# Attention in 64-query tiles and half-units, with plain heads' q and k loaded four tokens a row

## The edit

Scores are made for a whole unit at once, one bank for each head ("half-unit"), in tiles of 64 queries: plain tiles have 96 keys, dilated ones 80 (48 queries are used of 64). Two tiles stand above one another in the partitions of a bank. A score matmul contracts over the 64 rows of its own head, and K is stored once. Per batch there are 8 half-units in place of 14 quads, each with one maximum, one subtraction, one exponential of 128x480. The transposed probabilities go to two banks; ScalarE copies the first three blocks, VectorE the rest. Plain heads' q and k are loaded as the dilated ones were, four tokens a partition row (1 KB runs), and each of their evictions is made as two, one from each half of the partitions, with a stride of four elements at the destination. The masks are made from two halves, which VectorE adds; the stores of x are cut to the new layout.

```diff
-QP, KP = 96, 128
+QP = 96
-QUADS = 14
+HU = 8
+PQ, PK, PTILES = 64, 64 + WINDOW, S // 64
+PBLK = (PTILES + 1) // 2
+DQ, DK, DPARTS = 48, 48 + WINDOW, 3
+DBLK = 2 * DPARTS
+SW = 480
+PT_A = 3
+STEP_X = [[("d", 0, 0), ("d", 0, 1)], [("d", 1, 0), ("d", 1, 1)],
+          [("l", 0), ("p", 0, 0), ("p", 0, 1)], [("l", 1), ("p", 1, 0), ("p", 1, 1)]]
...
+def groups_of(u, first, last):
+    q = [] if last and u == 3 else [("q", 4 * (u + 1) + j) for j in range(4)]
+    x = [it for it in STEP_X[u] if not (first and it[0] in "dl")]
+    return q[0:2], q[2:3] + x[0:1], x[1:] + q[3:]
...
+        def blocks(u):
+            return (PBLK, PK) if u < 2 else (DBLK, DK)
+        def parts_of(u):
+            return (P + PQ if u < 2 else PT_A * P), blocks(u)[1]
...
             def load_qk(b, u):
-                for dst, src, srcd in ((qn[u], qv[0], qd[0]), (kn[u], qv[1], qd[1])):
+                for dst, src in ((qn[u], qd[0]), (kn[u], qd[1])):
                     for h in range(2):
-                        if u < 2:
-                            sp.dma_start(dst[:, :, h, :], src[b, 2 * u + h]).then_inc(qk_in[u], 16)
-                        else:
-                            sp.dma_start(dst[:, :, h, :], srcd[b, 2 * u + h]).then_inc(qk_in[u], 16)
+                        sp.dma_start(dst[:, :, h, :], src[b, 2 * u + h]).then_inc(qk_in[u], 16)
...
+            def scores(b, u):
                 pe.wait_ge(unit_ev, b * UNITS + 4 * (u + 1))
+                if not (isinstance(b, int) and b * HU + u == 0):
+                    pe.wait_ge(sub_done, b * HU + 2 * u)
+                nt, nk = blocks(u)
+                for h in range(2):
+                    pe.matmul(bank[h][:, 0:SW].rearrange("p (t c) -> p t c", t=nt), ident16, (m_plain if u < 2 else m_dil)[:, :, :],
+                              start=True, stop=False)
+                last = [None, None]
                 if u < 2:
+                    tiles = [(t % 2, t // 2, PQ * t) for t in range(PTILES)]
                 else:
+                    tiles = [(c, DPARTS * hh + a, HALF * hh + CL * c + DQ * a) for hh in range(2) for a in range(DPARTS) for c in range(2)]
+                for i, (g, j, at_) in enumerate(tiles):
+                    for h in range(2):
+                        rows = slice(D * h, D * h + D)
+                        last[h] = pe.matmul(bank[h][PQ * g:PQ * g + PQ, j * nk:(j + 1) * nk], QT[u % 2][rows, at_:at_ + PQ],
+                                            KT[u % 2][rows, at_:at_ + nk], start=False, stop=(i >= len(tiles) - 2))
+                for h in range(2):
+                    last[h].then_inc(s_done, 1)
+            def transposed(b, m):
+                u, h = m // 2 % 4, m % 2
+                nt, nk = blocks(u)
+                pr = probs[u % 2][h]
+                pe.wait_ge(exp_done, b * HU + (m + 1))
+                for part, bk, ev in ((range(PT_A), 2, pt_a), (range(PT_A, nt), 3, pt_b)):
+                    if not (isinstance(b, int) and b * HU + m == 0):
+                        pe.wait_ge(ev, b * HU + m)
+                    for i, j in enumerate(part):
+                        rows = PQ if u < 2 and j == PBLK - 1 else P
+                        last = pe.transpose(bank[bk][0:nk, i * P:i * P + rows], pr[0:rows, j * nk:(j + 1) * nk], ident[0:rows, 0:rows])
+                    last.then_inc(t_done, 1)
+            def values(b, m):
...
+                for j in range(nt):
+                    for g in range(2):
+                        if u < 2:
+                            t = min(2 * j + g, PTILES - 1)
+                            c0, vt = PQ * t, vn[u][:, t, h, :]
+                        else:
+                            c0, vt = P * j + PQ * g, vn[u][:, j % DPARTS, j // DPARTS, 2 * g + h, :]
+                        last = pe.matmul(bank[4 + h][PQ * g:PQ * g + PQ, j * (D + 1):(j + 1) * (D + 1)], PT[h][0:nk, c0:c0 + PQ], vt,
+                                         start=True, stop=True)
                 last.then_inc(pv_done, 1)
             def batch(b, behind, last=False):
...
+                for u in range(4):
+                    groups = groups_of(u, not behind, last)
+                    lag = u >= 1 or behind
+                    scores(b, u)
+                    for it in groups[0]:
                         item(b, it, rings)
+                    if lag:
+                        transposed(b, 2 * u - 2)
+                    for it in groups[1]:
+                        item(b, it, rings)
+                    if lag:
+                        transposed(b, 2 * u - 1)
+                    for it in groups[2]:
+                        item(b, it, rings)
+                    if lag:
+                        values(b, 2 * u - 2)
+                        values(b, 2 * u - 1)
...
-                if j < 2:
-                    nc.scalar.activation(QT[u % 2][:, c0:c0 + HALF], src[:, 0:HALF], ACT.Copy).then_inc(unit_ev, 1)
-                else:
-                    c0 += WINDOW
-                    nc.scalar.activation(KT[u % 2][0][0:D, c0:c0 + HALF], src[0:D, 0:HALF], ACT.Copy)
-                    nc.scalar.activation(KT[u % 2][1][D:P, c0:c0 + HALF], src[D:P, 0:HALF], ACT.Copy).then_inc(unit_ev, 1)
+                h, c0 = j % 2, HALF * (j % 2)
+                if u < 2:
+                    rows = slice(D * h, D * h + D)
+                    dst = QT[u % 2][rows, 0:S] if j < 2 else KT[u % 2][rows, WINDOW:WINDOW + S]
+                    dst = dst.rearrange("d (t p c r) -> d r c t p", t=2, p=QD, c=2)
+                    src = src[:, 0:HALF].rearrange("d (c t p) -> d c t p", c=2, t=2)
+                    nc.scalar.activation(dst[:, 0], src[0:D], ACT.Copy)
+                    nc.scalar.activation(dst[:, 1], src[D:P], ACT.Copy).then_inc(unit_ev, 1)
+                    return
+                dst = QT[u % 2][:, c0:c0 + HALF] if j < 2 else KT[u % 2][:, WINDOW + c0:WINDOW + c0 + HALF]
+                nc.scalar.activation(dst, src[:, 0:HALF], ACT.Copy).then_inc(unit_ev, 1)
...
+            def pt_copy(b, m):
...
+                nc.scalar.activation(PT[h][0:nk, 0:PT_A * P], bank[2][0:nk, 0:PT_A * P], ACT.Copy).then_inc(pt_a, 1)
             def exps(b, n):
+                act_e.wait_ge(sub_done, b * HU + (n + 1))
+                pr = probs[n // 2 % 2][n % 2]
+                nc.scalar.activation(pr, pr, ACT.Exp, scale=SCALE).then_inc(exp_done, 1)
             def batch(b, behind, last=False):
...
+                    for it in groups[0]:
                         item(b, it, rings)
+                    if lag:
+                        pt_copy(b, 2 * u - 2)
+                    for it in groups[1]:
+                        item(b, it, rings)
+                    if lag:
+                        pt_copy(b, 2 * u - 1)
+                    exps(b, 2 * u)
+                    for it in groups[2]:
+                        item(b, it, rings)
+                    exps(b, 2 * u + 1)
...
+            def pt_rest(b, m):
+                u, h = m // 2 % 4, m % 2
+                w, nk = parts_of(u)
+                dve.wait_ge(t_done, b * (2 * HU) + (2 * m + 2))
+                if not (isinstance(b, int) and b * HU + m < 2):
+                    dve.wait_ge(pv_done, b * HU + (m - 1))
+                nc.vector.tensor_copy(PT[h][0:nk, PT_A * P:PT_A * P + w], bank[3][0:nk, 0:w]).then_inc(pt_b, 1)
...
             def batch(b, behind):
+                for u in range(4):
+                    lag = u >= 1 or behind
+                    softmax(b, 2 * u)
+                    if lag:
+                        pt_rest(b, 2 * u - 2)
+                    softmax(b, 2 * u + 1)
+                    if lag:
+                        pt_rest(b, 2 * u - 1)
+                        normalise(b, 2 * u - 2)
+                        normalise(b, 2 * u - 1)
```

More of the change, by code:

```diff
@@ L81 @@
 FIRST_ROWS = -(-TG // (SR + 1)) + 1
-def pair_of(s):
-    return max(u for u in range(4) if FIRST_QUAD[u] <= s)
 def is_q(item):
     return item[0] == "q"
-def items_of(n, first, last):
-    return [it for it in STEP_ITEMS[n] if not (first and it[0] in "dl") and not (last and it[0] == "q" and it[1] >= UNITS)]
+def groups_of(u, first, last):
+    q = [] if last and u == 3 else [("q", 4 * (u + 1) + j) for j in range(4)]
+    x = [it for it in STEP_X[u] if not (first and it[0] in "dl")]
+    return q[0:2], q[2:3] + x[0:1], x[1:] + q[3:]
 def ring(first, last):
-    seq = [it for n in range(QUADS) for it in items_of(n, first, last)]
+    seq = [it for u in range(4) for group in groups_of(u, first, last) for it in group]
     out = {}
@@ L147, in build @@
         win_raw = at(IN_SPLIT, "win_raw", [P, KD, F2], f32, 32 * KB)
-        xo_p = at(STAGE, "xo_p", [QP, NQ, 4, D], f32)
-        xo_d = at(STAGE, "xo_d", [QD, 2, DIL, 4, D], f32)
+        xo_p = at(STAGE, "xo_p", [P, PBLK, 4, D], f32)
+        xo_d = at(STAGE, "xo_d", [P, DPARTS, 2, 4, D], f32)
+        probs = [[at(STAGE, f"probs{i}{h}", [P, SW], f32) for h in range(2)] for i in range(2)]
```

(208 more changed lines are left out.)

178 lines of the change are left out of this document (63 added, 115 removed).

## What the kernel has to compute

```python
def _attn_ref(q, k, v):                       # q, k, v: (4, 8, 576, 64)
    B, H, S, D = q.shape
    window, dilation = 32, 4
    scores = np.matmul(q, k.transpose(0, 1, 3, 2)) / np.sqrt(D)
    rel = np.arange(S)[:, None] - np.arange(S)[None, :]
    mask_plain = (rel >= 0) & (rel < window)
    mask_dil = (rel >= 0) & (rel < window * dilation) & (rel % dilation == 0)
    masks = np.stack([mask_plain if h < H // 2 else mask_dil for h in range(H)], axis=0)
    scores = np.where(masks[None], scores, -1e9)
    attn = np.exp(scores - np.max(scores, axis=-1, keepdims=True))
    attn = attn / (np.sum(attn, axis=-1, keepdims=True) + 1e-09)
    return np.matmul(attn, v)

def reference(q, k, v, ...):
    x = _attn_ref(q, k, v).transpose(0, 2, 1, 3).reshape(B * S, H * D)   # 2304 x 512
    x = _moe_ref(x, ...)          # 8 experts, each token goes to the one of the highest logit
    return _moe2_ref(x, ...)      # h = x @ w_in; g = piecewise(h); g @ w_out
```

## The kernel as it stood

| | before |
|---|---|
| median of 3 runs | 882.89 us (877.55 to 883.67) |
| profiled execution, its own time | 878.38 us |
| its span in the trace | 876.7 us |
| TensorE busy in the span | 812.5 us (93%) |
| VectorE busy | 384.7 us (44%) |
| ScalarE busy | 359.3 us (41%) |
| mean granted TensorE clock | 0.972 |

### One profiled run, no edit

How to read it: one execution, slowest core, us unless ns; L and a number is a source line. 1 busy time by engine, 2 the same in 40 slices (tenths; PEclk the granted TensorE clock), 3 DMA queues, 4 the chain that set the end, 5 groups by cost and what they waited for, 6 DMA issues and landing times.

```text
span 876.7 us, 15429 instructions
## 1 busy us (share of the span) xinstructions
PE 812.5 (93%) x5603; PEld 710.8 (81%) x5604; DVE 384.7 (44%) x773; ACT 359.3 (41%) x703; POOL 123.0 (14%) x178
## 2 busy tenths in 40 slices
PE   5999998186999999899999999999999999999994
PEld 4999997065888888687888898888888888899993
DVE  3878777841222112524454334443433444344441
ACT  4778775231222222524543333343333344344431
POOL 3341330011111011114100110020011001011001
PEclk9999999588999999999999999999999999999997
DMA  8986741395111112461123354242235424010000
GB/s 173 214 190 172 196 119 54 119 271 79 48 36 39 44 48 72 131 145 36 49 96 96 139 183 140 102 169 99 97 136 182 145 100 134 4 37 37 1 1 36
DMA packets 85894, 91.37 MB, mean 104 GB/s; under 512 B 53972, under 2 KB 59604, under 8 KB 85332
## 3 DMA queue, kind: packets, MB, share of 16 engines
q1 hardware_dynamic: 77380, 70.99, 28.1%
q0 software_dynamic: 5728, 14.71, 5.9%
q10 hardware_dynamic: 2736, 4.98, 1.7%
HBM read 75.69 MB, written 14.96 MB: 103 GB/s over the span
## 4 chain that ended last, share of the span: by engine, by line
PE 84%; DVE 4%; ACT 3%; issue 3%; DMA 3%; POOL 1%; POOLq 0%; ACTq 0%; SPq 0%; DVEq 0%
PE bank L888 21%; PE bank L890 21%; PE bank L889 21%; PE bank L790 5%; PE bank L818 3%; PE bank L971 2%; PE bank L953 2%; PE bank L900 2%; PE bank L803 2%; PE bank L780 1%; DMA xt<-x_tokens,who 1%; DMA token_by_row<-sorted_tok 1%; PE bank L983 1%; PE bank L873 1%; PE bank L743 1%
## 5 line engine op out<-in xcount | busy, mean ns | idle before, releaser
L1211 ACT ACTIVATE above<-bank,minus 128x384 f32<-128x384 f32 x96 | 55.8, 581 | 175.1 <-DVE ramp L1466 175.1
L1474 DVE TENSOR_TENSOR ramp<-ramp,above 128x384 f32<-128x384 f32 x96 | 53.6, 558 | 103.5 <-ACT ramp L1212 103.5
L1408 DVE TENSOR_TENSOR hT_l<-bank,hT_h 128x512 fp32r<-128x512 f32 x36 | 24.9, 691 | 142.7 <-ACT hT_h L1130 142.7
L1478 DVE TENSOR_TENSOR g_l<-ramp,g_h 128x384 fp32r<-128x384 f32 x96 | 53.6, 558 | 73.2 <-ACT g_h L1232 73.2
L1466 DVE TENSOR_SCALAR ramp<-bank 128x384 f32<-128x384 f32 x96 | 53.4, 556 | 66.1 <-PE bank L890 66.1
L1232 ACT ACTIVATE g_h<-ramp 128x384 fp32r<-128x384 f32 x96 | 50.4, 525 | 72.5 <-DVE ramp L1474 42.2
L888 PE MATMUL bank<-yT_a,win_h 128*128 128x384 f32 x192 | 64.7, 337 | 0.7 <-DVE yT_a L1459 0.7
L890 PE MATMUL bank<-yT_a,win_l 128*128 128x384 f32 x192 | 64.8, 337 | 0.0
L890 PE MATMUL bank<-yT_b,win_l 128*128 128x384 f32 x192 | 64.8, 337 | 0.0
L888 PE MATMUL bank<-yT_b,win_h 128*128 128x384 f32 x192 | 64.6, 337 | 0.0
L888 PE MATMUL bank<-w_h,xT_h 128*128 128x512 f32 x144 | 58.7, 408 | 6.3 <-DVE w_l L1398 3.5
(11 more groups left out here) (221 smaller groups left out, 1786.8 us busy)
## 6 DMA issues: line engine op xcount, KB each, us to landing
sw<-in_moe_w SPq DMA_DIRECT2D x64, 512.0 KB, 5.5
raw<-in_moe_w SPq DMA_DIRECT2D x16, 512.0 KB, 6.6
y_sorted<-y_sb ACTq DMA_DIRECT2D x19, 256.0 KB, 5.5
qn<-in_q SPq DMA_DIRECT2D x32, 144.0 KB, 3.2
kn<-in_k SPq DMA_DIRECT2D x32, 144.0 KB, 3.7
yraw<-y_sorted SPq DMA_DIRECT2D x6, 768.0 KB, 6.4
win_raw<-in_moe_w_in SPq DMA_DIRECT2D x4, 1024.0 KB, 8.2
vn<-in_v SPq DMA_DIRECT2D x16, 144.0 KB, 2.7
```

The lines of the kernel that those rows point to most:

```text
L1211: nc.scalar.activation(above[f % 2], u_bank[f % 3][:, 0:TG], ACT.Relu, bias=minus1).then_inc(r_done, 1)
L1408: nc.vector.tensor_tensor(hT_l[:, cs, :].rearrange("p c t -> p (c t)"), bank[3 + half_][:, :], hT_h[:, cs, :].rearrange("p c t -> p (c t)" ...
L1474: nc.vector.tensor_tensor(ramp[f % 2], ramp[f % 2], above[f % 2], ALU.add).then_inc(g_done, 1)
L1478: nc.vector.tensor_tensor(g_l[f % 2], ramp[f % 2], g_h[f % 2].bitcast(f32), ALU.subtract).then_inc(gl_done, 1)
```

## Expected

TensorE was taken to bound attention (32.8 of 33.9 us a batch), then ScalarE. Batches of 28 or 29 us save 5 us each, 20 in four, minus 1 or 2 for a longer drain: 864 us, range 849 to 877.

## Measured

Run time went up by 1.7%.

The changed kernel took 896.14 us (median of 4 runs, 893.88 to 904.85) against 882.69 us (4 runs of the kernel before): 1.0171 of the time before, 95% interval 1.0133 to 1.0209. It is slower, and outside the range that was given.

The account below looks back on a forecast made before the run.

Parts of the forecast that it names:

- TensorE would be relieved: Attention, per batch: score and value matmuls on part of the array overlap by two; TensorE falls from 33 to about 24 us.
- the 18 us for scores and values: Attention matmuls on TensorE: scores and values take about 18 us a batch, falling to some 10 if they overlap by two.
- The rival that would have made it slower: TensorE: 64-column weight loads do not overlap, keeping 33 us; coarser steps add 2 us a batch: 891 us; slower, 0.08.
- ScalarE would need 23 to 25 us a batch: Attention: exponentials and moved copies save about 5 us, dilated K eviction 3; plain evictions cost more; ScalarE then decides.
- Strided evictions were seen to be dearer: ScalarE, plain heads: eight evictions a unit write every fourth element; such writes already cost more, 558 ns mean against 409.
- a stall of about 1 us at each of the four units: Attention batch: coarser steps add about 1 us of stall at each unit, bringing a batch to 28 or 29 us.
- the forecast's 28: Attention: a batch was to take 28 or 29 us, stalls included, 5 us less than before.

## Review

### Why the prediction was wrong

The main cause: ScalarE's evictions of plain heads' q and k, made in halves since the change, walked their destination at every fourth element, 16 bytes from one write to the next, and took 0.68 us each. Eight of them stand in each step that loads a plain pair of heads (a step runs from one pair's masks to the next pair's; two of the four in a batch are such), in a row of work that TensorE waits for. With only the order of the same writes changed, to 8 bytes apart, they took 0.42 to 0.43 us, and the kernel went from 896.14 us (1.0171 of the time before) to 874.73 us (0.9897).

The prediction was 864 us, in steps:

- TensorE would be relieved, from 33 to about 24 us a batch, since matmuls on a quarter or half of the array overlap. Right in kind: a score record fell from 114 ns to 25 ns, a value record from 93 to 35 ns (5.3 us for 216 and 8.0 us for 228, in the run that evicts plain q and k densely). The Trainium skill says the same, "TensorEngine Tiling (Array Packing)", Tiling Modes: tiles load weights and multiply independently of one another. The size was off: TensorE was still busy 27.1 us a batch in that run, and 28.4 us with writes 8 bytes apart. Groups of matmuls overlap in time (in the kernel before they add up to about 46 us in a batch with 33.2 us busy), so what the records lose does not come off the busy time in full. And the 18 us for scores and values, from which the saving was taken, were more: 12.5 and 10.3 us in the third batch of the kernel before.
- The rival that would have made it slower, weight loads that do not overlap, did not come about, by the same figures. The kernel was slower for a reason that the prediction did not list as one.
- ScalarE would need 23 to 25 us a batch. Right: 24.4 us. Strided evictions were seen to be dearer, too.
- "With coarser steps, a stall of about 1 us at each of the four units brings a batch to 28 or 29 us." This step failed. ScalarE's work was summed over the batch and compared with TensorE's sum, but the strided evictions stand in two steps of four. In the second of them ScalarE cannot begin before TensorE's scores and first transposes, 3.6 us into the step; then it works 7.6 us without a pause, and TensorE's next scores wait for its last eviction: the two parts add up. In the first, TensorE waits for the evictions in between and ends last, with its value matmuls at the low clock (2.87 us against 1.62 at the full clock). A plain-loading step took 11.3 to 11.5 us and a batch 37.1, not 28. Without the strided evictions, the same coarser steps gave plain-loading steps of 6.3 to 7.0 us and a batch of 27.7 us. That this meets the forecast's 28 is in part luck: TensorE was busy 27.1 us of it and hardly stalled, where the sum had 24 us and four stalls of 1 us.
- The clock had no term in the sum. After the stretches where TensorE waits for ScalarE the granted clock fell to 0.5 (1.2 GHz) and stayed there for some 10 us of each batch. The Trainium skill has the mechanism in "TensorE: Matmul & The Clock Gate", HAM oscillation: idle gaps between bursts send the array back to its slow clock. The trace agrees. The low clock is a part of the loss, but not where it begins: with the writes 8 bytes apart it was 1.00 by itself in the third batch, and of the 3.5 us by which a plain-loading step there became shorter (11.3 to 7.7 us), 2.0 us are the eight evictions and 1.5 us came with the clock. With filler matmuls ahead of the waits, and the strided evictions kept, the clock was 1.00 too; such a step still took 10.5 us, and the time was 1.0154 of the time before. What the clock alone is worth in the whole kernel was not separated, since the fillers put work of their own on TensorE.

Each part of the change by itself: the coarser steps (a pair of heads' scores made at once) with q and k loaded as before and evicted densely took 868.38 us (0.9882), 12 us less than the 880.76 us of the kernel before beside them; the new loads and strided evictions in the old, finer steps took 902.91 us (1.0243), 22 us more than the same 880.76 us, the batch going from 34.2 to 42.6 us. Together they came out 13 us slower (896.14 against 882.69 us). Whether the loads in 1 KB runs were worth something is not shown: without them TensorE waited 5.3 us for a plain pair's k in the first batch of the kernel with coarser steps and dense evictions, and with them and writes 8 bytes apart it waited for no load behind the first; but the kernel before has the short runs too, and no such wait.

What stays open: the stage behind the attention, whose code is the same, took 693.2 to 709.0 us in the profiled executions that route the same tokens (698.8 before, 698.9 after the change). So part of what the attention gains is not seen in the total: with writes 8 bytes apart the experts start 7.9 us earlier than before, and the span of that profiled execution is no shorter (879.0 against 876.7 us); but it was one of the three longest of ten (880.62 us, where the median is 874.73). Why that stage varies was not tried.

### What to carry to other kernels

Judge a change by the step in which engines wait for one another, not by each engine's sum over the stage: where one engine can begin only after a part of the other's work, and the other goes on only after its last piece, the two parts add up, even where each engine is far from full on the average. When a layout makes an eviction strided, look at the distance between one write and the next; if the same elements can be walked so that two fall within 16 bytes, and the reads do the hopping, the stride was all but free here (0.42 to 0.43 us against 0.40 to 0.41). Where a layout is changed for the loads, price the eviction that undoes it, on the engine that has to do it.

### What was not expected of the hardware

Copies of 288 float32 columns from a bank on ScalarE took 0.40 to 0.41 us dense, 0.42 to 0.43 us with writes 8 bytes apart and 0.68 to 0.69 us with writes 16 bytes apart, at 64 and at 128 partitions. The kernel before had held the case already: its outputs of dilated heads were evicted with 16 bytes from write to write, the changed kernel's with 8 (line of the kernel, out<-in, count, busy us, mean ns, and idle time before; first the kernel before, then the changed one).

```profile
L1058 ACT ACTIVATE xT<-bank 128x288 f32<-128x288 f32 x2 | 1.2, 694 | 1.3 <-PE bank L756 1.3
```

```profile
L1069 ACT ACTIVATE xT<-bank 128x288 f32<-128x288 f32 x4 | 1.7, 429 | 0.0
```

The Trainium skill speaks of it in "SBUF — State Buffer", Door 1: the buffer has lines of 16 bytes and wants at least two accesses to each for full bandwidth. The runs agree with that: 0.42 to 0.43 us with two writes to 16 bytes, 0.68 to 0.69 with one. The same place gives four float32 elements as a stride that is still free; that is the 16 bytes that cost 0.68 us here, and the measurement decides. Reads from the bank that hopped by 144 elements, in the run with the other order of the writes, cost at most 0.03 us.
